# Softmax tail one slot later, six score rows and five streamed weight units in a fused attention and two-network kernel

### What does this kernel compute?

```python
def _attn_ref(q, k, v):
    scores = np.matmul(q, k.transpose(0, 1, 3, 2)) / np.sqrt(D)
    kth = np.partition(scores, -32, axis=-1)[..., -32:-31]       # the 32nd largest of each row
    scores = np.where(scores >= kth, scores, -1e9)
    attn = np.exp(scores - np.max(scores, axis=-1, keepdims=True))
    return np.matmul(attn / (np.sum(attn, axis=-1, keepdims=True) + 1e-09), v)

x = attention as (2304, 512)
h = x @ w_in                                # 512 x 2048
x = (h * (1 / (1 + np.exp(-1.702 * h)))) @ w_out         # 2048 x 512
out = ((x @ w1) * (x @ w2)) @ w3 @ w_out2   # 512 x 1024 twice, 1024 x 1024, 1024 x 512
```

### Which lines change?

The reciprocal of a tile (`invert`), its high part, its transposes and the weighing of its values each stand one slot later. The reciprocal now comes near the start of VectorE's slot. On GpSimd the low part of the tile of three slots ago comes after the epsilon of the tile of two slots ago and after the piece of a weight, no longer first. The ring of score rows has six rows in place of five; the ring of streamed weight units has five in place of six, and its spots are counted over the whole run. All units of the networks start one slot later, and with them the later splits of weights. Buffers that share memory with the smaller ring get two waits at the start of the run.

```diff
-RING = 5
+RING = 6
+W_RING = 5
 FF_RING = 6
@@
-FIRST_UNIT_SLOT = 4
+FIRST_UNIT_SLOT = 5
@@
-SPLIT_SLOTS = {first + i: number + i for first, number, n in ((18, 0, 8), (26, 8, 4), (31, 12, 8), (40, 20, 8))
+SPLIT_SLOTS = {first + i: number + i for first, number, n in ((18, 0, 8), (26, 8, 4), (32, 12, 8), (41, 20, 8))
                for i in range(n)}
-FIRST_LOAD_SLOT = 44
+FIRST_LOAD_SLOT = 45
@@ def weighed_in(slot):
-    t = Tile(slot - 4)
+    t = Tile(slot - 5)
@@
-    wr = sb("w_ring", [P, 6, 2, KD, P], FP16)
+    wr = sb("w_ring", [P, W_RING, 2, KD, P], FP16)
@@ sync: load_piece
                 wait(sp, piece_low[i % 2], pieces_lowered(i // 2))
+                if i == 0:
+                    sp.wait_ge(magnitudes_set, 8)
@@ sync: load_ahead
-                sp.wait_ge(second_done, SECOND * u.c + u.number + 1)
-                load_second((u.number + 6) % SECOND)
+                n = SECOND * u.c + u.number
+                if n + W_RING < SECOND * NCHUNK:
+                    sp.wait_ge(second_done, n + 1)
+                    load_second(n + W_RING)
@@ sync: step
-                send_probs(Tile(slot - 3))
+                send_probs(Tile(slot - 4))
@@ tensor: unit
-                    spot = u.number % 6
-                    pe.wait_ge(w2_loaded[spot], 16 * (SECOND // 6 * c + u.number // 6 + 1))
+                    n = SECOND * c + u.number
+                    spot = n % W_RING
+                    pe.wait_ge(w2_loaded[spot], 16 * (n // W_RING + 1))
@@ scalar: high_x2
                 act.wait_ge(x2_scaled, c + 1)
+                if c == 0:
+                    for stored in piece_stored:
+                        act.wait_ge(stored, 2 * 16 * 3)
@@ scalar: step
-                    sum_v(b, j, Tile(slot - 2))
-                high_probs(Tile(slot - 2))
+                    sum_v(b, j, Tile(slot - 3))
+                high_probs(Tile(slot - 3))
@@ vector: step
                 search(new, 0)
+                invert(Tile(slot - 3))
                 search(old, 4)
...
                 for u in before[-1:]:
                     gate(u)
-                invert(Tile(slot - 2))
                 search(new, 2)
@@ gpsimd: step
                 set_maximum(Tile(slot - 2))
-                low_probs(Tile(slot - 3))
-                add_eps(Tile(slot - 2))
                 if slot - 1 in SPLIT_SLOTS:
                     low_piece(SPLIT_SLOTS[slot - 1])
+                add_eps(Tile(slot - 2))
+                low_probs(Tile(slot - 3))
                 for u in before:
                     low_gate(u)
```

More of the change, by code:

```diff
@@ L346, in build @@
     split_more = sb("piece_split_more", [P, 2, 2, 2, KD, P], FP16, at=pinned["w_ring"] + 4 * DM * 2)
-    assert pinned["piece_split_more"] + 2 * 4 * KD * P * 2 <= pinned["x2_high"]
-    assert pinned["w_ring"] + KD * FF2 * 4 <= pinned["piece"]
+    assert pinned["piece_split_more"] + 2 * 4 * KD * P * 2 <= pinned["x2_low"]
+    assert pinned["w_ring"] + KD * FF2 * 4 <= pinned["piece_split"]
     ps = nc.alloc_psum_tensor("scores_ps", [P, 2, 512], FP32)
@@ L386, in build @@
     x2_high, x2_low = sem("x2_high"), sem("x2_low")
-    w2_loaded = [sem(f"w2_loaded{i}") for i in range(6)]
+    w2_loaded = [sem(f"w2_loaded{i}") for i in range(W_RING)]
     y_copied, y_stored = sem("y_copied"), [sem(f"y_stored{i}") for i in range(KD)]
@@ L571, in store_piece, with load_second @@
                                  ).then_inc(piece_stored[i % 4], 16)
-            def load_second(number):
-                spot = number % 6
-                sp.dma_start(wr[:, spot, :, :, :].rearrange("p a k j -> p (a k j)"), wx_d[number, :, :]
+            def load_second(n):
+                spot = n % W_RING
+                sp.dma_start(wr[:, spot, :, :, :].rearrange("p a k j -> p (a k j)"), wx_d[n % SECOND, :, :]
                              ).then_inc(w2_loaded[spot], 16)
             def load_ahead(u):
-                sp.wait_ge(second_done, SECOND * u.c + u.number + 1)
-                load_second((u.number + 6) % SECOND)
+                n = SECOND * u.c + u.number
+                if n + W_RING < SECOND * NCHUNK:
+                    sp.wait_ge(second_done, n + 1)
+                    load_second(n + W_RING)
             def store_y(u):
@@ L606, in step @@
                 for u in units_in(slot - 1):
-                    if u.second and not (u.c == NCHUNK - 1 and u.number + 6 >= SECOND):
+                    if u.second:
                         load_ahead(u)
@@ L626, in step @@
                         sp.wait_ge(stored, 2 * 16 * 3)
-                    for number in range(6):
-                        load_second(number)
+                    for n in range(W_RING):
+                        load_second(n)
                 if slot in V_LOADS:
```

### What does the profiler show before the change?

One profiled execution on the slowest core, in us unless ns is written; L12 is line 12 of the kernel. 1 busy time (PEld: TensorE's weight loads), 2 busy tenths in 40 slices (PEclk: granted clock), 3 DMA queues, 4 the chain that ended last, 5 costly groups with the idle time before them and its releaser, 6 DMA issues.

```text
span 1067.4 us, 21906 instructions
## 1 busy us (share of the span) xinstructions
PE 952.6 (89%) x7672; PEld 650.8 (61%) x7676; DVE 876.0 (82%) x1972; ACT 714.4 (67%) x1462; POOL 589.8 (55%) x826
## 2 busy tenths in 40 slices
PE   4668878787668999999899989999999999999998
PEld 1223345454445666776667767676677667787776
DVE  5688899999989999998999999989999999331020
ACT  3587776796877677777776678768876687442122
POOL 1354377777798555655775556546765566422111
PEclk9888988999889999999999999999999999999999
DMA  9963589977455654785467557763666357623364
GB/s 318 325 176 69 123 232 300 279 180 173 101 159 131 155 125 107 202 183 114 96 145 172 105 107 185 194 132 86 148 146 149 86 116 143 136 77 86 90 176 135
DMA packets 252174, 164.50 MB, mean 154 GB/s; under 512 B 196000, under 2 KB 208288, under 8 KB 251552
## 3 DMA queue, kind: packets, MB, share of 16 engines
q1 hardware_dynamic: 252064, 163.10, 62.5%
HBM read 102.76 MB, written 13.11 MB: 109 GB/s over the span
## 4 chain that ended last, share of the span: by engine, by line
PE 53%; DVE 14%; ACT 10%; issue 9%; POOL 8%; DMA 5%; SPq 1%; POOLq 0%; ACTq 0%; DVEq 0%
PE ff_ps L737 42%; PE x_T_ps L691 4%; PE scores_ps L672 4%; DVE search L1097 2%; DVE top L1094 2%; DVE search L1103 2%; DVE top L1086 2%; DMA w_T<-w_T_in 2%; DMA probs_T<-prob_rows 2%; POOL g_low L1378 1%; ACT prob_rows L890 1%; ACT scores L862 1%; DMA piece<-w 1%; POOL prob_rows L1356 1%; POOL scores L1354 1%
## 5 line engine op out<-in xcount | busy, mean ns | idle before, releaser
L737 PE MATMUL ff_ps<-x_high,w_ring 128*128 128x288 f16 x1024 | 199.0, 286 | 1.5 <-ACT x_out L917 1.1
L1356 POOL TENSOR_TENSOR prob_rows<-scores,prob_rows 128x576 f16<-128x576 f32 x144 | 184.8, 1283 | 12.0
L890 ACT ACTIVATE prob_rows<-scores,inverse_total 128x576 f16<-128x576 f32 x144 | 111.0, 771 | 58.3 <-DVE inverse_total L1114 47.6
L842 ACT ACTIVATE scores<-scores_ps 128x576 f32<-128x576 f32 x144 | 92.4, 642 | 81.0 <-POOL prob_rows L1356 54.5
L737 PE MATMUL ff_ps<-x_low,w_ring 128*128 128x288 f16 x512 | 146.4, 286 | 0.0
L737 PE MATMUL ff_ps<-x_T_high,w_in_high 128*128 128x288 f16 x448 | 131.5, 294 | 15.1 <-DVE gate L1127 10.9
L672 PE MATMUL scores_ps<-keys,queries 64*64 64x288 f32 (+1 forms) x1280 | 107.0, 442 | 38.5 <-ACT scores L842 29.9
L737 PE MATMUL ff_ps<-x_T_low,w_in_high 128*128 128x288 f16 x448 | 131.2, 293 | 0.0
L737 PE MATMUL ff_ps<-x_T_high,w_in_low 128*128 128x288 f16 x448 | 131.2, 293 | 0.0
L737 PE MATMUL ff_ps<-g_high,w_out_high 128*128 128x288 f16 x448 | 128.5, 287 | 0.0
L1378 POOL TENSOR_TENSOR ab_low<-gate,ab_high 128x288 f16<-128x288 f32 x64 | 46.9, 734 | 147.2 <-ACT ab_high L957 147.1
(11 more groups left out here) (120 smaller groups left out, 2176.7 us busy)
## 6 DMA issues: line engine op xcount, KB each, us to landing
w_ring<-second_weights SPq DMA_DIRECT2D x192, 256.0 KB, 3.0
queries<-q_T SPq DMA_DIRECT2D x32, 288.0 KB, 4.4
keys<-k_T SPq DMA_DIRECT2D x8, 576.0 KB, 6.4
out<-y_out SPq DMA_DIRECT2D x32, 144.0 KB, 2.4
w_T<-w_T_in SPq DMA_DIRECT2D x2, 2048.0 KB, 17.2
v_rows<-v_rows_in SPq DMA_DIRECT2D x4, 1024.0 KB, 6.7
w_in_whole<-w_in SPq DMA_DIRECT2D x4, 1024.0 KB, 16.4
piece<-w SPq DMA_DIRECT2D x8, 512.0 KB, 5.4
```

Source lines behind the costliest of these rows:

```text
L737: last = nc.tensor.matmul(out, stationary[i], moving[j], start=first and n == 0, stop=last_one and n == 2)
L842: act.activation(sc[:, t.ring(RING), :].rearrange("p (a b) -> p a b", a=2), ps[:, :, 0:HALF], ACT.Copy).then_inc(s_copied, 1)
L890: act.activation(rows[:, rows_place(t), 0, 0:S], sc[:, t.ring(RING), :], ACT.Copy, scale=rinv[:, r:r + 1]).then_inc(prob_high, 1)
L1356: pool.tensor_tensor(rows[:, rows_place(t), 1, 0:S], row, rows[:, rows_place(t), 0, 0:S], ALU.subtract).then_inc(prob_low, 1)
```

### What were the times without the change?

| | |
|---|---|
| median of 3 runs | 1067.9 us (1065.34 to 1068.33) |
| profiled execution | 1069.15 us, its span 1067.4 us |
| PE, matmuls | 952.6 us busy, 89% |
| DVE (VectorE) | 876.0 us, 82% |
| ACT (ScalarE) | 714.4 us, 67% |
| POOL (GpSimd) | 589.8 us, 55% |
| chain that ended last | PE 53%, DVE 14%, ACT 10%, issue 9%, POOL 8%, DMA 5% |

### Faster or slower?

The edit cost 3.0% of the run time.

The kernel after took 1099.72 us (median of 4 runs, 1097.46 to 1101.32) against 1068.12 us for the kernel before beside it: ratio 1.0303, 95% interval 1.0272 to 1.0334. It is slower by 3%. One of the four runs of the kernel before took 2840.14 us, and the ratio leaves it out. The profiled execution took 1101.32 us, its span 1099.5 us.

What follows compares the result with a forecast made beforehand. It took VectorE as the limit from 20 to 400 us, TensorE and VectorE to 900, then TensorE alone: 1067.9 - 9 - 5 - 3 + 4.5 = 1055.4 us; predicted 1055.5, range 1044 to 1068.

Steps and rivals of the forecast that it cites:

- The step that failed: Reciprocal leaves the one-slot chain: VectorE's 42.3 us wait for the total and ScalarE's 47.6 us for the reciprocal nearly vanish.
- The strongest other side: Freed waits return as gate waits, gates' low parts queueing on GpSimd; about 1072.5 us; no own chance, slower overall 0.13.
- the steady part: 400 to 900 us, TensorE and VectorE near full: half of TensorE's 18.7 us idle time gained, 9 us.
- the part ahead of it: VectorE-limited stretch: 5 us gained of 10.8 idle from 160 to 400 us, 3 of 22.0 from 20 to 160.
- Six rows: ScalarE's copy no longer waits 54.5 us for the low part; TensorE's scores waited 29.9 us for that copy.
- The extra slot of units: Units begin one slot later, so three more units of 12 matmuls stand in the TensorE-limited tail: 4.5 us lost.
- The ring of five weight units: One streamed weight slot fewer leaves four units, about 6 us, to land a load: cost 0.

Runs made afterwards that it cites:

- table turned to match: Kernel before with all units one slot later and the units-per-slot table turned by one place, so weighing slots hold two units again: 1080.94 us, ratio 1.012.
- the fastest kernel: Kernel with the low part one slot later too (1052.0 us), changed to seven score rows and four weight units: 1044.49 us, ratio 0.9772 to the kernel before.

### Why was the prediction wrong?

The prediction was 1055.5 us, with 0.77 for faster; the kernel took 1099.7 us. The waits that it wanted gone did go: ScalarE's 47.6 us for the reciprocal and 54.5 us for a free score row vanished, and VectorE's 42.3 us for the total fell to 17.7. What it had at nothing was a new wait in their place.

**The step that failed: the reciprocal and the high part moved, the waits around them gone, so everything gets slack.** The probabilities are split in two fp16 parts: ScalarE makes the high part, GpSimd the low part out of it. The change moves the high part one slot later and leaves the low part in the slot where it was. What the low part would then wait for, and who waits behind it, the prediction put at nothing without a reason. Before, the low part read a high part made a slot earlier; after, it waits for one made at the end of ScalarE's same slot. GpSimd walks its slot in order, so the low part's 2.0 us and the gates' low parts stand ahead of the threshold over maximum of the next tile, which releases ScalarE's next exponentials, behind which come the copy, the gates and the next high part. That closes a ring of ScalarE and GpSimd: with two gates' low parts in it a lap took 6.65 us on average, with four 7.4 us, in slots that had taken 6.0 us on average. ScalarE's wait for the threshold grew from 11.9 to 211.9 us and a slot to 6.5 us on average from 400 to 900 us. This is the main cause, shown by three ways out of it. With the high part ahead of the mask the kernel took 1061.9 us; with the low part a slot later too, 1052.0 us; with most of the gates' low parts taken out of the ring, 1062.7 us. Each takes back more than the 31.6 us that were lost, with all other parts of the change in place.

**The strongest other side looked at the right queue and had the wrong price.** It said that the freed waits would come back as waits for gates, whose low parts queue on GpSimd behind probabilities that come later in the slot, and gave 1072.5 us, nothing but the extra slot of units. The large new waits were not for gates but between high part, low part and threshold. A ring's cost is not bounded by the waits before: it is its own length against the slot's. Adding its pieces from the profile of the kernel before would have shown it: exponentials with their total 1.0 us, copy 0.6, high part 0.8, low part 2.0, threshold over maximum 0.4, 4.8 us together, and for each gate that falls in between 0.4 us on ScalarE and 0.7 to 0.8 on GpSimd, so past 6.0 us with two.

**Which waits were worth something.** The prediction took 9 us from the steady part (400 to 900 us) and 8 us from the part ahead of it. With the ring open, in the kernel with the low part a slot later too (1052.0 us), the last search started 22.0 us earlier, nearly all of it won ahead of 400 us: 63 of its 144 slots had begun by then against 59 before, and from there a slot took (885.8 - 400) / 81 = 6.0 us, as before. TensorE's busy time from 400 to 900 us grew by only 3.0 us. So 1052.0 us lies near the predicted 1055.5 by luck: it is another kernel, and the split was wrong. While TensorE and VectorE were both 96% busy, freed waits of other engines bought nothing. From 20 to 160 us they did: of VectorE's 22.0 us idle there it spent 13.8 waiting for the total and 7.6 also ahead of the reciprocal, where the profile names no releaser; with the ring open 8.2 us of these were left, and it was 130.9 us busy in place of 118.0.

**Six rows.** ScalarE's 54.5 us at its copy, where it waited for a free score row, were counted among the gains. In the kernel before, six rows without any move gave a ratio of 1.0004 (0.9985 to 1.0024); the wait moved to the reciprocal (47.6 to 81.6 us). With the ring open, and the copy waiting 51.0 us again, one row more did pay: seven in place of six, with four weight units in place of five, took 1052.0 to 1044.5 us. The Trainium skill, Perfetto Trace Analysis, Optimization Strategy, says that a gap that repeats on the engine that should be saturated can mean too little buffer memory. Here the gap was on ScalarE, 67% busy in the kernel before and so not that engine; one row more was worth nothing with one order of work and 7.5 us with another.

**The extra slot of units.** Its 4.5 us in the tail held: what follows the last search grew by 3.6 us with late units alone (table turned to match), by 4.9 us with the low part a slot later too and by 6.7 us in the kernel after. But late units alone also put off the last search by 10.6 us, ratio 1.012 in all, and 1.0219 without the turned table, when the slots of weighing got three or four units. Why the starting part loses those 10.6 us, most of them between 289 and 369 us, stays open; in the whole change, where the weighing moves along, it does not show as a loss.

**The ring of five weight units** cost nothing, as predicted: alone in the kernel before it gave a ratio of 1.0008 (0.9995 to 1.002), and four units did not stop the fastest kernel.

### What carries over to other kernels?

When one step of a pipeline is moved by a slot, count for each of its producers and consumers how many slots lie between them afterwards; a gap that goes from one to zero between two engines that walk fixed orders can close a ring, and its length, added from the durations in the profile, has to stay well under the slot. A wait seen in a profile is a gain only if the engine behind it is the limit there, and a buffer more pays only where the order lets it. Move coupled tables with the step: units per slot to the slots of weighing, sends to the slot of what they send.

### What did the runs show that was not expected?

An order on one in-order engine moved this kernel by more than any buffer. With the same tiles, GpSimd's two orders (low part of the probabilities ahead of the epsilon or behind it) gave 1202.5 and 1099.7 us. With the low part given a slot of slack, putting it ahead of the 0.3 us threshold over maximum cost 1069.9 against 1052.0 us.

The position of an operation has a late bound as well as an early one: in the kernel with seven rows, the high part earlier (1080.4 us) ran into the transposes of the row buffer, 59.7 us of waits, and the low part later (1114.9 us) made TensorE wait 54.7 us for the transposes, where the same kernel without these moves (1044.5 us) has 8.5 and 17.4 us. A transpose took 3.4 us from issue to landing in the median of the kernel after, over half a slot.
